# Second feed-forward layer's last product by Strassen's seven block products, in groups of 256 tokens

### What is the reference?

```python
# attention: q, k, v are (4, 8, 576, 64); only the 32 highest scores of a row are kept
scores = q @ k.T / 8;  scores[below the 32nd highest] = -1e9;  x = softmax(scores) @ v
x = x.reshape(2304, 512)          # after moving the heads last
# first feed-forward layer, (512, 2048) and (2048, 512), fp32
h = x @ w_in;   g = h - tanh(h);  x = g @ w_out
# second feed-forward layer, the same shapes, other weights
h = x @ w_in;   g = where(h > 0, h, exp(min(h, 0)) - 1);  out = g @ w_out
```

### What does the change do?

Only the second layer and the preparation of its weights change. The second layer now runs in nine groups of 256 tokens, with eight steps in each; a step has 256 hidden columns, so that the tokens, the hidden columns and the output columns each have two halves. `h2` of a step is 24 matmuls 256 wide. The last product of a step is Strassen's scheme: seven products of 128 x 128 by 128 x 256 blocks instead of eight, each in three fp32r terms, 21 matmuls 256 wide. The left operands are the four blocks of the activation (two of which become differences) and three sums; the right operands are the same combinations of the blocks of `w_out`, formed on DVE as each pair of row blocks arrives, then split by ACT (high) and POOL (low). These combinations take 7 blocks of 256 columns for each step where the plain weights took 4. The seven products stay in PSUM over the eight steps of a group; at its end ACT copies and DVE adds them into the output rows. The parts of the second layer's input are split by ACT and POOL in the last step of the group before.

The diff, cut to its core (places in SBUF, load and save calls, and deletions of the old loops are left out):

```diff
+        PAIRS2 = FC // 2
+        STEPS = GROUPS * PAIRS2
+        ACC = (0, 1, 2, 3, B_Y, B_Y + 1)
+        X_SUMS, X_ENDS = slice(4, 7), slice(0, 4)
+        PRODUCT = {1: (6, 6), 2: (5, 0), 3: (0, 2), 4: (3, 1), 5: (4, 3), 6: (1, 4), 7: (2, 5)}
+        PLACE = {3: (0, 0), 5: (0, 1), 2: (1, 0), 4: (1, 1), 1: (2, 0), 6: (2, 1), 7: (3, 0)}
+        def product(g, m):
+            slot, half = PLACE[m]
+            return ps[:, ACC[(4 * g + slot) % len(ACC)], half * N:(half + 1) * N]
+        def late_half(p, which, half):
+            w = w2c[p][which].rearrange("p b n -> p (b n)")
+            return w[:, half * (WCOLS // 2):(half + 1) * (WCOLS // 2)]
+        W2_IN_AT = {10: (0, 1), 11: (2, 3), 14: (4, 5), 15: (6, 7), 16: (8, 9)}
+        W2_IN_STEP = {0: (10, 11), 2: (12, 13), 3: (14, 15)}
+        SUMS_AT = {3: 0, 5: 1, 7: 2, 9: 3, 13: 4}
+        SUMS_STEP = {1: 5, 4: 6, 5: 7}
+        HIGH_AT = {4: (0,), 5: (1,), 6: (2,), 7: (3,), 8: (4,), 9: (5,), 12: (6,), 13: (7,)}
+        HIGH_STEP = {0: (8, 9), 2: (10,), 3: (11,), 5: (12, 13), 6: (14, 15)}
+        LOAD_AT = {4: 3, 7: 4, 11: 5, 14: 6}
...
+            def h2(k):
+                g, p = divmod(k, PAIRS2)
+                after(pe, elu_done, k - 1)
+                if k < 2:
+                    pe.wait_ge(g_done_late, CHUNKS - EARLY - 1 + k)
+                for kc in range(KC):
+                    if p == 0:
+                        if g == 0:
+                            pe.wait_ge(yt_split, kc + 1)
+                        else:
+                            pe.wait_ge(yt_split_late, (g - 1) * KC + kc + 1)
+                    if g == 0 and p % 2 == 0:
+                        pe.wait_ge(w2_split, p // 2 * KC + kc + 1)
+                    for j in (0, 1):
+                        cs = slice((2 * p + j) * P, (2 * p + j + 1) * P)
+                        for i, (l, r) in enumerate(((win_hi, yt_hi), (win_lo, yt_hi), (win_hi, yt_lo[g % 2]))):
+                            mm = pe.matmul(ps[:, B_H + k % 2, j * N:(j + 1) * N], l[:, kc, cs], r[:, kc, :],
+                                           start=(kc == 0 and j == 0 and i == 0),
+                                           stop=(kc == KC - 1 and j == 1 and i == 2))
                 mm.then_inc(h2_done, 1)
...
+            def high_terms(k, m, first=False):
+                g, p = divmod(k, PAIRS2)
+                x, w = PRODUCT[m]
+                for i in (0, 1):
+                    pe.matmul(product(g, m), xs[k % 2][0][:, x, :], w2c[p][i][:, w, :],
+                              start=(first and p == 0 and i == 0), stop=False)
+            def low_term(k, m, last=False):
+                g, p = divmod(k, PAIRS2)
+                x, w = PRODUCT[m]
+                return pe.matmul(product(g, m), xs[k % 2][1][:, x, :], w2c[p][0][:, w, :],
+                                 start=False, stop=(last and p == PAIRS2 - 1))
+            def y2(k):
+                g, p = divmod(k, PAIRS2)
+                if g == 0:
+                    pe.wait_ge(w2o_split, 2 * p + 2)
+                if k == 0:
                     pe.wait_ge(copied, T)
                     pe.wait_ge(turned_copied, T)
                     pe.wait_ge(x_out, EVENTS)
-                if f == 0:
-                    after(pe, res_act, g * (CPB // 2))
-                    after(pe, res_dve, g * (CPB // 2))
-                if g == 0:
-                    pe.wait_ge(w2o_split, f + 1)
-                for j in range(CPB // n):
-                    c = f * (CPB // n) + j
-                    for t in range(n):
-                        ts = slice((j * n + t) * P, (j * n + t + 1) * P)
-                        for i, (l, r) in enumerate(((g2_hi, wout_hi), (g2_hi, wout_lo), (g2_lo, wout_hi))):
-                            mm = pe.matmul(ps[:, t, :], l[:, f % 2, ts], r[:, c, :],
-                                           start=(c == 0 and i == 0), stop=(c == FC - 1 and i == 2))
-                mm.then_inc(ff_done, 1)
+                if p == 0:
+                    if g == 1:
+                        pe.wait_ge(y_copied, TILES)
+                    if g > 1:
+                        pe.wait_ge(res_added, 8 * (g - 1))
+                pe.wait_ge(xs_high, k + 1)
+                high_terms(k, 2, first=True)
+                high_terms(k, 5, first=True)
+                pe.wait_ge(xe_high, k + 1)
+                high_terms(k, 3)
+                high_terms(k, 4)
+                pe.wait_ge(xs_split, k + 1)
+                pe.wait_ge(xe_split, k + 1)
+                low_term(k, 2)
+                low_term(k, 5)
+                low_term(k, 3, last=True)
+                mm = low_term(k, 4, last=True)
+                if p == PAIRS2 - 1:
+                    mm.then_inc(half_done, 1)
+                if p == 0 and g > 0:
+                    pe.wait_ge(res_copied, 4 * g)
+                    pe.wait_ge(res_added, 8 * g - 4)
+                high_terms(k, 1, first=True)
+                high_terms(k, 6)
+                high_terms(k, 7, first=True)
+                low_term(k, 1)
+                low_term(k, 6, last=True)
+                low_term(k, 7, last=True).then_inc(ff_done, 1)
...
-            h2(0, CPB, 1)
-            for g in range(B + 1):
-                n, n_next = CPB if g < B else TAILS, CPB if g + 1 < B else TAILS if g < B else 0
-                for f in range(steps2(n)):
-                    y2(g, n, f)
-                    if f + 2 < steps2(n):
-                        h2(g, n, f + 2)
-                    elif n_next:
-                        h2(g + 1, n_next, f + 2 - steps2(n))
+            h2(1)
+            for k in range(STEPS):
+                y2(k)
+                if k + 2 < STEPS:
+                    h2(k + 2)
...
-            def w2_out_high(c):
-                if c % CPB == 0:
-                    sc_e.wait_ge(w2s[FB + c // CPB], DMA)
-                hi, _, raw = w2_out_piece(c)
-                high(hi, raw).then_inc(w2o_high, 1)
+            def w2_out_high(n):
+                sc_e.wait_ge(w2o_done, n // 2 + 1)
+                high(late_half(n // 2, 0, n % 2), late_half(n // 2, 2, n % 2)).then_inc(w2o_high, 1)
...
+            def copy_products(g):
+                sc_e.wait_ge(half_done, g + 1)
+                after(sc_e, saved, GN * g * DMA)
+                high(res[:, 0, N:2 * N], product(g, 3)).then_inc(res_copied, 1)
+                high(res[:, 1, N:2 * N], product(g, 3)).then_inc(res_copied, 1)
+                nc.scalar.activation(res[:, 0, 0:N], product(g, 5), ACT.Copy, scale=-1.0).then_inc(res_copied, 1)
+                high(res[:, 1, 0:N], product(g, 2)).then_inc(res_copied, 1)
+            for k in range(STEPS):
+                g, p = divmod(k, PAIRS2)
+                hi, _, raw, e = xs[k % 2]
+                sc_e.wait_ge(h2_done, k + 1)
+                after(sc_e, ff_done, k - 1)
+                nc.scalar.activation(e[:, :], ps[:, B_H + k % 2, :], ACT.Exp).then_inc(exp_done, 1)
+                if p == PAIRS2 - 1 and g + 1 < GROUPS:
+                    for kc in range(KC):
+                        yt_high_part(g + 1, kc)
+                sc_e.wait_ge(x_sums, 2 * k + 2)
+                high(hi[:, X_SUMS, :], raw[:, X_SUMS, :]).then_inc(xs_high, 1)
+                sc_e.wait_ge(x_ends, k + 1)
+                high(hi[:, X_ENDS, :], raw[:, X_ENDS, :]).then_inc(xe_high, 1)
+                if k == 0:
+                    for j in range(GN):
+                        copy_y(GROUPS - 1, j)
+                if p == 0 and g > 0:
+                    copy_products(g - 1)
+                for n in W2_IN_STEP.get(k, ()):
+                    w2_in_high(n)
+                for n in HIGH_STEP.get(k, ()):
+                    w2_out_high(n)
+            copy_products(GROUPS - 1)
...
+            def w2_out_sums(p):
+                raw = w2c[p][2]
+                ve.wait_ge(w2o[p], 2 * DMA)
+                nc.vector.tensor_tensor(raw[:, 4:6, :], raw[:, 0:2, :], raw[:, 2:4, :], ALU.add).then_inc(w2o_sums, 1)
+                nc.vector.tensor_tensor(raw[:, 6, :], raw[:, 0, :], raw[:, 3, :], ALU.add).then_inc(w2o_sums, 1)
+                ve.wait_ge(w2o_sums, 2 * p + 2)
+                nc.vector.tensor_tensor(raw[:, 1:3, :], raw[:, 1:3, :], raw[:, 0:4:3, :], ALU.subtract).then_inc(w2o_done, 1)
...
+            def first_sums(g):
+                ve.wait_ge(res_copied, g * 4 + 3)
+                c = res[:, 0, N:2 * N]
+                nc.vector.tensor_tensor(c, product(g, 5), c, ALU.add).then_inc(res_added, 1)
+                ve.wait_ge(res_copied, g * 4 + 4)
+                c = res[:, 1, N:2 * N]
+                nc.vector.tensor_tensor(c, c, product(g, 2), ALU.subtract).then_inc(res_added, 1)
+                c = res[:, 0, 0:N]
+                nc.vector.tensor_tensor(c, product(g, 4), c, ALU.add).then_inc(res_added, 1)
+                c = res[:, 1, 0:N]
+                nc.vector.tensor_tensor(c, product(g, 4), c, ALU.add).then_inc(res_added, 1)
+            def last_sums(g):
```

(119 more changed lines are left out.)

173 lines of the change are left out of this document (53 added, 120 removed).

### What did one profiled run look like?

One profiled execution on the slowest core, in us unless ns is written; L12 is line 12 of the kernel. 1 busy time (PEld: TensorE's weight loads), 2 busy tenths in 40 slices (PEclk: granted clock), 3 DMA queues, 4 the chain that ended last, 5 costly groups with the idle time before them and its releaser, 6 DMA issues.

```text
span 1173.1 us, 24047 instructions
## 1 busy us (share of the span) xinstructions
PE 1118.1 (95%) x8240; PEld 1006.8 (86%) x8240; DVE 811.3 (69%) x2256; ACT 739.2 (63%) x1741; POOL 613.1 (52%) x941
## 2 busy tenths in 40 slices
PE   3568999999999999999999999999999999999997
PEld 2457999999999999999999999988888888888886
DVE  7899999999999999999999982455322322222121
ACT  5898889888889888898888884444322222222221
POOL 3898768766769767688676661022222222222221
PEclk9767999999999999999999999999999999999999
DMA  6331023001131010131100103430020020010000
GB/s 186 115 124 50 14 80 88 17 15 37 35 104 45 16 33 11 46 92 51 34 15 15 33 2 120 160 116 1 1 72 1 1 72 1 1 54 1 1 36 18
DMA packets 53032, 56.08 MB, mean 48 GB/s; under 512 B 9136, under 2 KB 36272, under 8 KB 52912
## 3 DMA queue, kind: packets, MB, share of 16 engines
q1 hardware_dynamic: 52912, 54.55, 15.6%
HBM read 45.09 MB, written 9.44 MB: 46 GB/s over the span
## 4 chain that ended last, share of the span: by engine, by line
PE 86%; POOL 5%; issue 3%; DVE 3%; ACT 2%; DMA 0%; SPq 0%; POOLq 0%; ACTq 0%; DVEq 0%
PE ps L589 17%; PE ps L610 17%; PE ps L572 16%; PE ps L554 16%; PE ps L506 7%; PE ps L533 7%; PE ps L518 5%; POOL kT_high_low L968 1%; PE ps L519 1%; DVE best L843 1%; DVE work L851 1%; POOL scores L984 1%; POOL w_in_lo L946 1%; POOL qT_twice_lo L960 0%; POOL xT_lo L951 0%
## 5 line engine op out<-in xcount | busy, mean ns | idle before, releaser
L843 DVE MAX8 best<-work 128x8 f32<-128x288 f32 x576 | 320.3, 597 | 0.1
L1032 POOL TENSOR_TENSOR elu_lo<-elu_h,elu_hi 128x512 fp32r<-128x512 f32 x72 | 92.8, 1289 | 357.9 <-ACT elu_hi L644 357.9
L851 DVE MATCH_REPLACE8 work<-best,work 128x288 f32<-128x288 f32 (+1 forms) x432 | 232.3, 543 | 0.0
L926 DVE TENSOR_SCALAR exp_h<-exp_h 128x512 f32<-128x512 f32 x72 | 30.8, 428 | 239.9 <-ACT exp_h L784 239.9
L572 PE MATMUL ps<-gT_hi,w_out_hi 128*128 128x256 f32 x576 | 173.0, 300 | 1.6 <-ACT yT_of_tiles L644 1.1
L784 ACT ACTIVATE exp_h<-ps 128x512 f32<-128x512 f32 x72 | 43.0, 597 | 199.0 <-PE ps L589 199.0
L554 PE MATMUL ps<-xT_hi,w_in_hi 128*128 128x256 f32 x576 | 162.9, 283 | 0.4 <-POOL xT_lo L951 0.4
L554 PE MATMUL ps<-xT_hi,w_in_lo 128*128 128x256 f32 x576 | 163.0, 283 | 0.0
L554 PE MATMUL ps<-xT_lo,w_in_hi 128*128 128x256 f32 x576 | 163.0, 283 | 0.0
L572 PE MATMUL ps<-gT_hi,w_out_lo 128*128 128x256 f32 x576 | 162.1, 281 | 0.0
L572 PE MATMUL ps<-gT_lo,w_out_hi 128*128 128x256 f32 x576 | 161.9, 281 | 0.0
(11 more groups left out here) (70 smaller groups left out, 2896.9 us busy)
## 6 DMA issues: line engine op xcount, KB each, us to landing
kT_raw<-kT SPq DMA_DIRECT2D x64, 144.0 KB, 2.9
qT_twice_raw<-qT SPq DMA_DIRECT2D x128, 64.0 KB, 2.2
w_in_raw<-w_in SPq DMA_DIRECT2D x8, 1024.0 KB, 5.2
w_out_raw<-w_out SPq DMA_DIRECT2D x8, 1024.0 KB, 5.4
ffn_yT<-yT_of_tiles SPq DMA_DIRECT2D x18, 256.0 KB, 2.7
v_rows<-v SPq DMA_DIRECT2D x16, 256.0 KB, 3.0
yT_raw<-ffn_yT SPq DMA_DIRECT2D x4, 1024.0 KB, 5.5
out<-out_rows SPq DMA_DIRECT2D x16, 256.0 KB, 2.4
```

The lines of the kernel that those rows point to most:

```text
L843: nc.vector.max(best[:, u.t % 3, 1 + n * EIGHT:1 + (n + 1) * EIGHT], row(u, n)).then_inc(done, 1)
L851: nc.vector.match_replace(row(u, n), best[:, u.t % 3, 1 + n * EIGHT:1 + (n + 1) * EIGHT], row(u, n), LOWEST).then_inc(chain if n < 2 else ...
```

### How fast was the old version?

| | before |
|---|---|
| median of 3 | 1174.85 us |
| the profiled execution's own time | 1174.85 us |
| its span in the profile | 1173.1 us |
| PE busy | 1118.1 us, 95% |
| DVE, ACT, POOL busy | 811.3, 739.2, 613.1 us |
| PE in the chain that ended last | 86% |
| mean of one ACT exponential, 128x512 | 597 ns |
| mean of one DVE minimum-and-add, 128x512 | 428 ns |
| mean of one POOL subtraction, 128x256 (`gT_raw`) | 740 ns |
| last matmuls of the kernel begin, in the chain | 1164.68 us |

### What was expected?

The prediction took the second layer to be bound by TensorE: -20 us of steps, +2 at group ends, +1.5 at the end, +4 and +1 for weights, about -12, giving 1162 us, range 1155 to 1170 us.

### Faster or slower?

Run time went up by 1.4%.

The changed kernel takes 1190.64 us (median of four, 1190.51 to 1192.1) where the kernel before takes 1174.84 us: 1.0139 times as long, with a 95% interval of 1.0127 to 1.0151. The profiled execution is the slowest of the four, 1192.1 us; its span is 1190.3 us, 17.2 us over the 1173.1 us of before.

The account below looks back on a forecast made before the run.

Parts of the forecast that it names:

- What the change bought: Second layer's 72 steps: 5.33 us each, 384 us in all instead of 403.6 us, about 20 us less.
- The chain between the two products: Second layer's steps, exponential to low part: about 4.7 us, covered by 5.33 us of other matmuls and another 0.95.
- The 2 us that were put at eight group ends: Second layer's group ends, where first sums must be done before PE goes on: a few tenths each, together 2 us.
- The end: End of the kernel: four additions in a row where it had one copy, 1.5 us more.
- What the weights cost: Forming w_out combinations: 4 us of waits in the first layer's last group, 1 us in the second layer's first.
- 1.97 us for what took 1.29 alone: Trace reading: DVE is slower beside a busy POOL, which uses up most of the chain's slack.
- The way to the other side that was named: Second layer's steps: POOL and DVE hold each other up, chain passes 6.3 us, step 5.75 us, about 1184 us; slower 0.06.
- The forecast's own sum: Whole kernel: -20 + 2 + 1.5 + 4 + 1, put at about -12 us, giving 1162 us.

### Why was the prediction wrong?

**What the change bought.** Forecast: 72 steps of 5.33 us instead of 403.6 us in all, 20 us less. Measured: 5.40 us a step, 14.8 us less. The mechanism was right; the term was mis-sized, because 0.1185 us for a matmul 256 wide was read from a stretch in which such matmuls alternate with twelve 512 wide. Where all are 256 wide each takes 0.120 us. The trace of before has such a stretch, the first layer's last group, where 12 matmuls 256 wide come every 1.44 us.

**The chain between the two products.** Forecast: about 4.7 us, covered by 5.33 us of other matmuls and by the first eight of the product. That held: from the exponential's start to the end of DVE's low part the chain takes 4.65 us (901.07 to 905.72 us), and from 850 to 1150 us TensorE is busy in all of 300 us. The 2 us that were put at eight group ends did not come: the last 62 steps before the last `h2` take 5.40 us each, group ends included.

**The end.** Forecast 1.5 us more for four additions in a row. Measured: from the last matmul's end to the end of the kernel 7.3 us where it took 5.3, 1.9 us more; counted from the last `h2`, with the shorter products in it, 1.7.

**What the weights cost.** Forecast: 4 us of waits in the first layer's last group and 1 us in the second layer's first. Measured: 12.8 and 17.0 us lost. This is the step that failed. Its 25 us by themselves turn the forecast gain of 12 us into a loss; the other terms add about 4 us. The prediction named what goes into a slot of 2.9 us of the last group (1.8 us of sums for each pair of row blocks on DVE, two low parts of 2.25 us on POOL), but worked the 4 and the 1 us out from nothing, and counted no time there in which one engine stands still for the other.

**The cause.** DVE's instructions that read both operands from SBUF, and its minimum-and-add, stand still while POOL subtracts in SBUF. The change gives POOL sixteen subtractions of 2.1 us (the low parts of the combinations of `w_out`), each started as soon as ACT has made the high part, in the middle of chains that need DVE within less. DVE's subtraction of 256 columns took 2.13 us in place of 0.42, and ended 0.26 us after POOL's. With POOL's subtractions cut to 8 columns, and DVE's and ACT's work whole, the kernel took 1166.8 us instead of 1190.6: 24 us of the 30 that were lost. With the same subtractions given to DVE, so that all the work is done and DVE has more of it, it took 1176.4 us. That POOL, the slower engine, was merely late with its results is not the main reason: of TensorE's 19.2 us of waits none is for a low part of the weights, and one, of 2.2 us, is for another result of POOL's. The hold is also mutual. With each of POOL's subtractions cut into seven, DVE's subtraction of 256 columns took 0.68 us at most where it had taken up to 2.14, but a piece of POOL's that needs 0.42 us alone took 0.57 us on average, and the kernel still took 1186.4 us.

The prediction had seen the trace. It read "1.97 us for what took 1.29 alone" as DVE running slower beside POOL, and charged DVE's slack with it. The row is two operations of 0.69 us, and the first was stopped until POOL's own subtraction was over at 789.14 us:

```profile
787.85 1.29 POOL L1032 TENSOR_TENSOR elu_lo<-elu_h,elu_hi 128x512 fp32r<-128x512 f32 x1 [4.31 <-ACT elu_hi L644]
```

Read like that, the price is set by POOL's instruction and not by DVE's. Eight of 2.1 us then fall into slots of 2.9 us, of which the layer's own chain (ACT 0.38, DVE 0.42, ACT 0.42, DVE 0.42 us and what lies between them) takes 1.7 us before the change; up to 1 us a slot would stand over, about 8 us by this estimate, before the sums, the first group and the clock.

The Trainium skill, "SBUF — State Buffer", section "Who interferes with whom", says that a DVE instruction with two SBUF inputs contends with a GpSimd instruction that reads SBUF and not with one that only writes it; its "Summary: rules for kernel authors" says that the second one to issue is blocked until the first finishes. The trace agrees: the addition with two SBUF inputs took 2.34 us beside the subtraction and 0.42 us beside a fill of the same width; the operation that reads one operand from PSUM kept its 0.69 us beside the subtraction; and a subtraction of POOL's that began inside a sum of DVE's took 2.46 us for 2.12.

**How the loss grew.** TensorE waited for 19.2 us between 720 and 836 us, and 30 us were lost. A part of the rest is the clock: it was granted at 0.50 from 826.0 to 836.2 us and at 0.51 from 747.4 to 750.9 us, each time behind waits of 2 to 3 us, and the 24 matmuls from 830.71 on took 5.46 us where they take 2.88 at full clock, 2.4 GHz. By the starts of the matmuls in these two stretches the clock cost about 4.6 us. Some of what is left is in the counting of the waits: the profile counts one from the end of the matmul before it, 0.28 us after that one's start, where the next would have started after 0.12, which is 0.16 us for each of 15 waits, and the second matmul after a wait comes 0.19 to 0.22 us behind the first. The last 2 us or so were not traced.

**The rival reasons.** The amount of DVE's own work does count: with its sums filled in by DMA and POOL's work kept the kernel took 1179.5 us. But without POOL's work the sums cost little: 1166.8 us with them, 1163.2 us without. That ACT's copies hold up the next exponential is not borne out: they were whole in the run that took 1166.8 us. Nor is it the loads: the run with 1163.2 us moved more by DMA than the changed kernel.

**The way to the other side that was named** had DVE and POOL hold each other up in every step, with 5.75 us a step and 1184 us. The mechanism was the right one and the place wrong: it acted for 100 us around the change of layers, where POOL's instructions are long. Nor does its price follow from the prediction's own terms: 72 steps longer by 0.42 us are 30 us on 1162, about 1192 us. That this would be close to the measured time is luck, since the steady steps took 5.40 us. The forecast's own sum, too, gives 1163 and not 1162 us. In the steady steps POOL's subtraction is 1.02 us, and DVE's low part, which meets it, takes 1.01 us on average instead of about 0.7; the chain has room for that.

**Strassen's products were not the fault.** With the weights' sums and low parts on DVE, the first two sets formed in the idle time at the end of attention and one piece of work put into DVE's wait for ACT, the complete kernel took 1167.45 us, 0.9935 of the kernel before (0.9923 to 0.9948). With both the sums and the low parts of the weights cut to 8 columns it took 1163.2 us: about 12 us is what seven products for eight are worth here, and the forecast of 1162 us would have needed weights that cost nothing.

### What carries over to other kernels?

Work moved to POOL to relieve DVE does not run beside DVE's instructions that read both operands from SBUF: count it as DVE's, at POOL's rate, and in whole instructions of POOL's. If it must be done while DVE is in a critical chain, DVE's own instruction is the cheaper one (1.1 us for 2.1 here), and cutting POOL's into seven shortened each hold but not the sum (1186.4 us for 1190.6). A change that saves a little in every steady step is decided by its one-off preparation: price that stretch by itself, slot by slot, before the steady gain.

### What did the runs show of the hardware?

- A held DVE instruction shows as a long one and not as idle time: 2.13 us for 0.42. Means by group hide it (945 ns over 13); two lines of the same shape with different times in a timeline show it.
- POOL's fill, which reads nothing, did not hold an addition with two SBUF inputs (0.42 us), but did hold a minimum-and-add with one SBUF input (0.67 us for 0.42, in all four that met a fill). The section of the Trainium skill named above says that `tensor_scalar` can enter a mode that uses both ports and then contends; this agrees, and so does its speed: it takes 0.42 us for 512 columns, where a subtraction of 512 takes 0.69.
- The hold is mutual. POOL's subtractions of 128 columns follow each other every 0.42 us while DVE reads nothing from SBUF, and three of them took 2.12 us for 1.31 beside DVE's sums.
- A subtraction of POOL's on 128 columns takes 0.46 us when nothing holds it, one on 896 columns 2.12 us, one on 8 columns 0.24 us: by these some 0.2 us of each does not depend on its width. The Trainium skill, "GPSIMD Engine Reference", section "Performance versus the Vector engine", gives POOL 1.96 times DVE's time for an addition of two fp32 tensors of 2048 columns; here 512 columns took 1.29 us on POOL and 0.69 us on DVE, 1.87 times.
- Matmuls 256 wide came every 0.120 us when all are of that width, and the weight loads are then busy the whole time (300.0 of 300 us from 850 to 1150). Among 512-wide ones, 24 of them took 2.84 to 2.85 us, 0.1185 us each. That the loads set the 0.120 us was not tried.
